# Handing over from the first expert layer to the second: subtractions moved to GpSimd, and three pieces of work reordered

## What was changed

Four things are changed, all at the hand-over. The last four subtractions that split the first weights of layer 1 go from VectorE to GpSimd (`late_low`), two ahead of the store of layer 0's last tile, one behind it, one behind the gather of the first early tile. `star_count` on TensorE goes from the middle of the high products of `down_last` to behind them. In layer 1 `table_rows` goes behind `up(1)`, as it stood in layer 0 already. In layer 1 ScalarE does `x_high(0)` behind the 11 activations of `apart` and not ahead of them.

```diff
-    def exps(act, x_high):
+    def exps(act):
         act.wait_ge(st.shifted, 1)
         act.activation(t.r[0][:, 0:nt * E], t.r[0][:, 0:nt * E], ACT.Exp).then_inc(st.expd, 1)
         if ranked:
             return
-        x_high(0)
         act.wait_ge(st.rows_known, 1)
         for i in range(by_act):
             act.activation(t.apart[:, i, :], t.iota_row[:, :], ACT.Abs, bias=t.c[:, 2, i:i + 1], scale=-1.0)\
...
+        def late_low(k, here):
+
+            pool.wait_ge(after.w_hi, k + 1)
+            pool.tensor_tensor(t.W[:, bass.ds(here + (k * WCH + WBUF), WCH)], t.stage[:, k % RING, :],
+                               t.W[:, bass.ds(here + k * WCH, WCH)].bitcast(F32), ALU.subtract)\
+                .then_inc(after.w_lo, 1)
...
         put_late(pool.snap(tiles - 1), 0)
+        if layer == 0:
+            here, _ = halves(pool, active(pool))
+            late_low(KD, here)
+            late_low(KD + 1, here)
         put_late(tiles, 1)
         if layer == 0:
+            late_low(KD + 2, here)
             pool.wait_ge(s.early_listed, 2)
             pool.indirect_dma_start(out=t.xin[:, :], out_offset=None, in_=dst[0:(ET1 + 1) * P, :],
                                     in_offset=bass.IndirectOffsetOnAxis(ap=t.e_idx[:, 0:1], axis=0))\
                 .then_inc(after.x_loaded, 16)
+            late_low(KD + 3, here)
...
                 if layer == 0 and c == 3:
-                    star_count(t, s, pe)
                     logits(0)
+            if layer == 0:
+                star_count(t, s, pe)
             pe.wait_ge(st.h_split, 2 * i)
...
         turn_h(0)
-        if layer:
-            table_rows(pe)
         up(1, 0, here)
-        if not layer:
-            table_rows(pe)
+        table_rows(pe)
         down(1, 0, here)
...
-            exps(act, None)
+            exps(act)
             h_high(0)
             place_some(act)
         else:
-            exps(act, x_high)
+            exps(act)
+            x_high(0)
             place_some(act)
...
             star_preview(t, s, dve, 0)
-            here, _ = halves(dve, active(dve))
-            w_low(after, 0, here, range(KD, KD + 1))
             add_logits(0)
             star_preview(t, s, dve, 1)
             dve.wait_ge(st.y_turned, 1)
         gate_y(tiles)
         if layer == 0:
             star_preview(t, s, dve, 2)
-            w_low(after, 0, here, range(KD + 1, NCH))
             add_logits(1)
```

## What the kernel has to compute

```python
def _moe2_ref(x, modality_id, w_gate, modality_bias, w1, w2):
    logits = x @ w_gate + modality_bias[modality_id]
    e_idx = np.argmax(logits, axis=1)
    logits_s = logits - logits.max(-1, keepdims=True)
    probs = np.exp(logits_s)
    probs /= probs.sum(-1, keepdims=True) + 1e-09
    gate_w = probs[np.arange(N), e_idx]
    for e in range(E):
        mask = e_idx == e
        h = np.maximum(x[mask] @ w1[e], 0.0)
        out[mask] = gate_w[mask, None] * (h @ w2[e])
    return out

def reference(**kwargs):
    ...
    x = _moe_ref(x=x, **moe_kwargs)      # the same, without the modality bias
    return _moe2_ref(x=x, **moe2_kwargs)
```

## Where the time went without the edit

| | before |
|---|---|
| median of 3 runs | 1003.37 us (1003.16 to 1003.95) |
| profiled execution, time | 1003.95 us |
| profiled execution, span | 1002.2 us |
| PE busy | 957.7 us (96%) |
| DVE busy | 610.3 us (61%) |
| ACT busy | 388.5 us (39%) |
| POOL busy | 186.0 us (19%) |
| chain that ended last | PE 91%, DVE 4%, issue 2% |

### Its profile

How to read it: one execution, slowest core, us unless ns; L and a number is a source line. 1 busy time by engine, 2 the same in 40 slices (tenths; PEclk the granted TensorE clock), 3 DMA queues, 4 the chain that set the end, 5 groups by cost and what they waited for, 6 DMA issues and landing times.

```text
span 1002.2 us, 18976 instructions
## 1 busy us (share of the span) xinstructions
PE 957.7 (96%) x5420; PEld 813.6 (81%) x5421; DVE 610.3 (61%) x1631; ACT 388.5 (39%) x717; POOL 186.0 (19%) x261
## 2 busy tenths in 40 slices
PE   6999999999989999999999999789999999999994
PEld 4999999999878888888888888567888888888883
DVE  5666666667678979888897978894322234222241
ACT  5555555555524424424343333243222233222230
POOL 2002830000112312121221211111211112111110
PEclk9999999999989999999999999989999999999997
DMA  9877964740224616333351516003311115111110
GB/s 182 170 154 191 284 144 102 152 145 18 64 65 168 209 43 209 126 129 130 128 199 52 206 46 210 33 22 128 125 42 42 42 64 179 42 42 42 42 42 9
DMA packets 138412, 110.73 MB, mean 110 GB/s; under 512 B 101839, under 2 KB 114175, under 8 KB 138240
## 3 DMA queue, kind: packets, MB, share of 16 engines
q1 hardware_dynamic: 125808, 74.46, 26.9%
q0 software_dynamic: 11072, 35.69, 10.7%
q10 hardware_dynamic: 1488, 0.04, 0.1%
HBM read 87.36 MB, written 23.33 MB: 110 GB/s over the span
## 4 chain that ended last, share of the span: by engine, by line
PE 91%; DVE 4%; issue 2%; DMA 1%; ACT 1%; DVEq 0%; SPq 0%; POOL 0%; ACTq 0%; POOLq 0%
PE PS L1550 29%; PE PS L1570 29%; PE PS L343 8%; PE PS L365 8%; PE PS L1558 5%; PE PS L353 4%; PE PS L300 2%; PE PS L1539 2%; PE PS L329 2%; PE PS L320 1%; DMA xin<-attended,early_rows 1%; DMA k_rows<-in_k_dram 1%; PE PS L1330 0%; PE PS L1586 0%; DVE val L1057 0%
## 5 line engine op out<-in xcount | busy, mean ns | idle before, releaser
L1550 PE MATMUL PS<-W,xT_high 128*128 (+1 forms) x864 | 273.9, 398 | 5.8 <-DVE xT_low L1731 3.5
L1570 PE MATMUL PS<-W,hT_high 128*128 (+1 forms) x848 | 270.7, 400 | 0.0
L1550 PEld LDWEIGHTS PS<-W,xT_high 128*128 128x128 f32 x864 | 160.0, 190 | 37.2 <-issue 6.6
L1570 PEld LDWEIGHTS PS<-W,hT_high 128*128 128x128 f32 x848 | 155.2, 188 | 33.8
L1550 PE MATMUL PS<-W,xT_low 128*128 (+1 forms) x432 | 169.8, 393 | 0.0
L1570 PE MATMUL PS<-W,hT_low 128*128 (+1 forms) x424 | 167.6, 395 | 0.0
L1675 ACT ACTIVATE hT_high<-PS 128x512 fp32r<-128x512 f32 x110 | 59.9, 597 | 274.8 <-PE PS L1558 274.8
L1758 DVE CUSTOM_DVE_ANT_0 products<-y,gate_columns 128x512 f32<-128x512 f32 x216 | 134.2, 687 | 0.0
L1731 DVE TENSOR_TENSOR xT_low<-PS,xT_high 128x512 fp32r<-128x512 f32 x56 | 38.7, 690 | 148.3 <-ACT xT_high L1664 148.1
L590 ACT ACTIVATE pbuf<-biased_scores,nmax 128x256 f32<-128x256 f32 (+1 forms) x192 | 87.3, 488 | 105.3 <-DVE nmax L448 104.1
L1670 ACT ACTIVATE h<-PS 128x512 f32<-128x512 f32 x110 | 65.7, 598 | 160.9 <-PE PS L1550 159.9
(11 more groups left out here) (316 smaller groups left out, 1095.3 us busy)
## 6 DMA issues: line engine op xcount, KB each, us to landing
stage<-in_moe_w_dram SPq DMA_DIRECT2D x80, 512.0 KB, 5.1
mixed<-y POOLq DMA_DIRECT2D x30, 256.0 KB, 2.3
q_rows<-in_q_dram SPq DMA_DIRECT2D x32, 192.0 KB, 3.7
k_rows<-in_k_dram SPq DMA_DIRECT2D x32, 192.0 KB, 3.6
v_rows<-in_v_dram SPq DMA_DIRECT2D x32, 192.0 KB
attended<-x_rows SPq DMA_DIRECT2D x16, 384.0 KB, 3.2
v_before<-in_v_dram SPq DMA_DIRECT2D x32, 150.0 KB
stage<-in_moe_w_dram POOLq DMA_DIRECT2D x8, 512.0 KB, 10.2
```

The lines of the kernel that those rows point to most:

```text
L1550: last = pe.matmul(t.PS[:, f, :], lhs[:, c, :], t.W[:, bass.ds(w + part, 512)], start=c == 0 and n == 0, stop=c == KD - 1 and n == 2)
L1570: last = pe.matmul(t.PS[:, 2, :], lhs[:, c, :], t.W[:, bass.ds(off + (c * D + part), D)], start=c == 0 and n == 0, stop=c == KF - 1 and n ...
```

## On the chip

Slower: a run takes 1.1% more time than it did.

| | before | after |
|---|---|---|
| median | 1003.50 us (1003.16 to 1003.95, 4 runs) | 1014.17 us (1013.77 to 1017.65, 4 runs) |
| profiled execution, time / span | 1003.95 / 1002.2 us | 1018.2 / 1016.3 us |
| DVE busy | 610.3 us (61%) | 610.1 us (60%) |
| POOL busy | 186.0 us | 194.8 us |
| mean granted PE clock | 0.983 | 0.979 |

The ratio is 1.0113, with a 95% interval of 1.0091 to 1.0137: the change costs 10.7 us. The prediction was 1011.6 us with a range up to 1014.0, so the direction was right, the size was too small by 2.6 us, and the median lies just above the range. The profiled execution of the changed kernel took 4 us more than its median.

The account below looks back on a forecast made before the run. TensorE was taken to bound nearly the whole span, with a serial chain through VectorE from about 635 to 668 us. The terms 1.0 + 3.9 + 1.2 + 2.1 = 8.2 us gave 1011.6 us, between 1009 and 1014.

Parts of the forecast that it names:

- two reorderings in the routing of layer 1: Layer 1 routing: `x_high(0)` behind `apart` delays the numbering 3.9 us; `table_rows` behind `up(1)` costs 1.2 plus 2.1 us.
- the move to GpSimd taken as free: Ahead of layer 0's last logits: four subtractions of about 1.2 us leave VectorE, freeing at most 0.3 us; no cost priced.
- `star_count` behind the products: Second half of the high products: the scan reading `star_count` starts about 1.3 us later, costing about 1.0 us.
- The strongest way to the other side: Layer 1 routing: table and `x_low(0)` hidden, VectorE starts routing earlier, about 1000 us; chance of faster 0.02.

## Afterwards

### Why the time rose by more than was forecast

**The main cause: two reorderings in the routing of layer 1.** The kernel before, with these two alone (ScalarE's split of the first early tile behind 11 activations, and TensorE's table of slots behind the second `up`), took 1010.55 us against 1003.20: 7.35 of the 10.7 us that the whole change cost. The prediction had 7.2 us for them, 3.9 for the first and 1.2 + 2.1 for the second. In the traces the first adds 3.83 us between the end of the numbering and VectorE's subtraction, and the second adds 3.34 us between the second `up` and the summing of values: 1.2 us of its own matmuls and a wait of 2.08. Put back in the changed kernel one at a time, each step returned to its length of before within 0.02 us. Both forecasts came from finding, for the moved piece, the other engine's next instruction that needs it, and were right in mechanism and size (the prediction worked the wait out as 2.0 us and entered 2.1 in its sum; it measured 2.08).

**The step that failed: the move to GpSimd taken as free.** The prediction said that moving four subtractions off VectorE "frees little", at most 0.3 us, and priced no cost. It looked only at who waits for whose result. The kernel before with this move alone took 1007.33 us against 1003.20, 4.1 us more (2.70 in its profiled execution). The profiled execution was the fastest of its six. While GpSimd runs a subtraction of 2.35 us on operands in SBUF, some operations of VectorE do not finish. A comparison of 264 elements took 2.79 us instead of 0.43, and in another kernel, where the subtraction came a little later, that comparison kept its 0.43 us and a scalar operation of 33 elements took 2.35 us instead of 0.18. With the subtractions back on VectorE both were short again. In the changed kernel this stands on the chain once, with 2.36 us in layer 1's choice of experts, and that alone would bring the forecast of 1011.6 to 1014.0. The times confirm the size only roughly: with the subtractions back on VectorE the changed kernel took 1013.19 us, 1.0 less by the medians. A second such stall, 1.82 us at the choice of the early rows, was off the chain in the changed kernel, since TensorE had gone on to the second half of the products; with `star_count` in its old place TensorE waited 1.6 us for it.

The Trainium skill, on the page "SBUF — State Buffer", section "Who interferes with whom", says that VectorE and GpSimd share one pair of SBUF ports as an exclusive lock, that a VectorE instruction with two SBUF inputs contends with a GpSimd instruction that reads SBUF, that `tensor_scalar` can contend in a two-port mode, and that `tensor_reduce` never does. The traces agree in all three kinds: a `tensor_tensor` on two SBUF inputs at 2.79 us, two `tensor_scalar` at 2.06 and 2.35 us, a reduction beside the same subtraction at 0.16 us. Whether those two `tensor_scalar` ran in a two-port mode no trace shows.

**`star_count` behind the products** was forecast to put VectorE's scan, which reads its result, back by 1.3 us, and to cost 1.0 with the 0.3 that the lighter VectorE gives back. That holds where the products run at the full clock: in the changed kernel with the subtractions back on VectorE, the scan started 2.20 us behind the start of their second half and not 0.89, 1.31 us more. Put back alone in the changed kernel, it changed the time by 0.6 us only (1013.58 against 1014.17), inside the spread. The traces give the reason: in its old place TensorE waits for the stalled choice of the early rows, and the scan comes 1.44 us later than before, about as much as the new place costs. By the steps at the full clock the whole change is then an estimated 1.3 - 0.3 + 2.4 + 3.8 + 3.3 = 10.5 us, against 10.7 measured.

In the changed kernel's profiled execution, 4 us slower than its median, the scan came 4.29 us later and not 1.31, the largest single step of that trace: the high products ran at half the clock and took 6.66 us instead of 4.23. In all four traces with `star_count` in the new place the granted clock had fallen within the first half of these products, and in the four with it in the old place it was 1.00 there. In two of those four it fell later, without a cost that the steps show. TensorE's instructions were the same up to the point where the clock fell, so the new place has not been shown to be the cause.

**The granted clock** was left out of the sum. In the changed kernel's profiled execution it adds, against the steps of before, about 0.9 us in the first `up` and 1.0 us from the summing of values to the next `up` (the matmuls take 4.66 us and not 3.00, and TensorE's idle time behind them shrinks from 1.41 to 0.78), besides the high products named above. The same wait of 2.08 us ahead of that sum was followed by the full clock in two traces and by a lower one in three. The Trainium skill's page "TensorE: Matmul & The Clock Gate", section "What's actually happening", says that the number of slow matmuls differs from run to run of one kernel. Only one execution of each kernel has a trace, so no trace here shows that, but the mean granted clock of every execution goes with its time. The changed kernel took 1013.77 to 1014.52 us in the three executions at 0.980 to 0.982, and 1017.65 and 1018.20 in the two at 0.977 and 0.979. The kernel before took 1001.22 to 1002.31 us in three executions at 0.986 to 0.988, and 1003.26 to 1005.88 in six at 0.980 to 0.983. That makes the clock the likely source of the 4 us by which single executions of the changed kernel differ; no run tests it.

**The strongest way to the other side**, VectorE starting the routing earlier for being less busy, was worth the 0.3 us that the prediction gave it. With the subtractions alone moved, the last logits came 1.03 us earlier behind the scan. 0.77 of that is TensorE's last logits at a higher clock, 1.06 us and not 1.83; the other 0.26 is VectorE adding them at once, where before it was still subtracting. Against it stood 1.44 + 2.23 us of the two stalls.

### What to carry to other kernels

Moving elementwise work from a busy VectorE to an idle GpSimd has a price even when no semaphore joins them: read which operations of VectorE on the critical chain will run beside it, and what their operands are, and count up to one whole GpSimd instruction for each that is held up (here 1.8 to 2.4 us beside instructions of 2.35). For a reordering on one engine, find the next instruction on another engine that needs the moved piece and the slack that it has there; at a serial hand-over between stages that gave 7.2 us for 7.35 measured. Where the engine that bounds the rest idles at such a hand-over, leave room in the range for its clock: two executions of the changed kernel lie 3 to 4 us above the other three.

### What the runs showed of the hardware that was not expected

- A VectorE operation of 22 to 264 elements a partition beside a GpSimd `tensor_tensor` of 128x1024 f32 took 2.04 to 2.82 us instead of 0.18 to 0.43. GpSimd's own time did not grow: 2.34 to 2.38 us for each, also for the one that met no VectorE operation.
- The recorded starts do not tell which of the two is held. The long comparison is recorded at 653.25 us, 0.13 us ahead of the subtraction at 653.38, and was held through all of it. A multiplication of 128x8 f32 with both inputs in SBUF, recorded at 635.51 and so 0.05 us ahead of the subtraction at 635.56, took its usual 0.17 us.
- Operations that read PSUM ran beside the same subtraction at their usual length: the addition of logits, one input in PSUM, took 0.17 us at 638.94 us, within the 4.71 us of the first two subtractions. With the subtractions alone moved, the scan of L1051, which reads PSUM and SBUF, took 0.19 us beside the second of them.
- `sum_values`, 33 short matmuls, took 3.00 or 4.66 us for the same work, with the granted clock of the stretch at 1.00 or 0.79.
